# Weight maxima spread by TensorE, a shorter begin, and the softmax rows turned ahead of the convolutions

**Profiler page.** The page is one execution under the profiler, slowest core; times in us unless marked ns, Lnnn a source line. Parts: engine busy times, 40 slices in busy tenths (PEclk is TensorE's granted clock), DMA queues, the critical chain, the costliest instruction groups (busy, mean ns, idle before and its releaser), DMA issues. The chain is left out here.

```text
span 882.4 us, 25418 instructions
## 1 busy us (share of the span) xinstructions
PE 798.0 (90%) x7439; PEld 582.4 (66%) x7440; DVE 640.0 (73%) x1626; ACT 476.2 (54%) x1055; POOL 361.1 (41%) x401
## 2 busy tenths in 40 slices
PE   3998966687577999999999999999999999999994
PEld 1554533263433788877777777777777777777773
DVE  4666744748996798887777777777777777777773
ACT  1555433504154455556666666666666666666662
POOL 6001000200103233334566666666666666666652
PEclk9999987876588999999999999999999999999998
DMA  8999922797502233333444454444444444444441
GB/s 219 272 315 323 315 51 73 202 285 158 164 0 55 80 86 89 86 93 109 110 113 112 112 112 112 112 112 111 112 112 111 110 110 110 110 111 112 111 112 23
DMA packets 98707, 115.21 MB, mean 131 GB/s; under 512 B 13072, under 2 KB 71808, under 8 KB 98528
## 3 DMA queue, kind: packets, MB, share of 16 engines
q1 hardware_dynamic: 80352, 97.56, 39.3%
q0 software_dynamic: 17536, 16.91, 11.9%
q10 hardware_dynamic: 768, 0.07, 0.1%
HBM read 39.74 MB, written 27.77 MB: 77 GB/s over the span
## 5 line engine op out<-in xcount | busy, mean ns | idle before, releaser
L1716 PE MATMUL ps<-w2hl,x_ring 128*128 x1848 | 339.3, 326 | 0.0
L1359 DVE SCALAR_TENSOR_TENSOR x_ring<-ps,x_ring 128x512 f16<-128x512 f32 x462 | 297.2, 685 | 17.4 <-ACT x_ring L830 13.9
L830 ACT ACTIVATE x_ring<-ps 128x512 f16<-128x512 f32 x462 | 250.7, 594 | 108.1 <-PE ps L1695 105.5
L633 POOL DMA_INDIRECT stage<-pay_rows,row_id x146 | 143.0, 980 | 256.4 <-PE ps L1695 189.4
L1716 PEld LDWEIGHTS ps<-w2hl,x_ring 128*128 128x128 f16 x1848 | 171.0, 98 | 90.9 <-issue 1.0
L647 POOL DMA_INDIRECT out_rows<-x_ring,row_out x146 | 182.8, 1252 | 58.3 <-issue 42.5
L1720 PE MATMUL ps<-w2hl,x_ring 128*128 x1848 | 190.9, 247 | 1.0 <-DVE x_ring L1359 1.0
L1720 PEld LDWEIGHTS ps<-w2hl,x_ring 128*128 128x128 f16 x1848 | 159.9, 98 | 31.5 <-DVE x_ring L1359 1.6
L1695 PE MATMUL ps<-c,x_ring 96*128 96x128 f16 x1848 | 142.6, 220 | 0.5 <-DVE c L1352 0.5
L836 ACT ACTIVATE x_ring<-ps,scl 128x192 f32<-128x192 f32 x146 | 61.5, 421 | 116.0 <-PE ps L1720 116.0
L1695 PEld LDWEIGHTS ps<-c,x_ring 96*128 96x128 f16 x1848 | 120.8, 98 | 1.0 <-issue 0.8
(11 more groups left out here) (347 smaller groups left out, 701.6 us busy)
## 6 DMA issues: line engine op xcount, KB each, us to landing
x_ring<-a_room SPq DMA_DIRECT2D x231, 192.0 KB
x_ring<-in_x SPq DMA_DIRECT2D x7, 1536.0 KB, 11.9
out_rows<-zero SPq DMA_DIRECT2D x14, 768.0 KB, 8.8
stage<-in_moe_w SPq DMA_DIRECT2D x13, 768.0 KB, 8.1
a_room<-in_moe_w SPq DMA_DIRECT2D x8, 768.0 KB, 9.3
x_ring<-in_moe_w SPq DMA_DIRECT2D x5, 768.0 KB, 12.3
stage<-pay_rows,row_id POOLq DMA_INDIRECT x146, 2.8
out_rows<-x_ring,row_out POOLq DMA_INDIRECT x146, 2.3
```

The lines of the kernel that those rows point to most:

```text
L633: g.indirect_dma_start(crow[:, n % CR, :], None, pay[:, :], bass.IndirectOffsetOnAxis(ap=row_id[:, n:n + 1], axis=0)).then_inc(g_in[n % CR ...
L830: a.activation(hh[:, m % 2, 4 * half:4 * half + 4, :].rearrange("p j q -> p (j q)"), ps[:, 2 + 2 * (m % 2) + half, :], ACT.Relu).then_inc( ...
L1359: last = v.scalar_tensor_tensor(hl[:, m % 2, 4 * half:4 * half + 4, :].rearrange("p j q -> p (j q)"), ps[:, 2 + 2 * (m % 2) + half, :], 0. ...
L1716: t_.matmul(ps[:, 6 + b % 2, 0:2 * D], hh[:, m % 2, j, :], w, start=k == 0 and j == 0, stop=False)
```

**Old kernel.**

| what | value |
|---|---|
| time, median of 3 runs | 880.82 us (879.3 to 884.31) |
| profiled execution, its own time | 884.13 us |
| its span | 882.4 us |
| TensorE busy | 798.0 us, 90% of the span |
| VectorE busy | 640.0 us, 73% |
| ScalarE busy | 476.2 us, 54% |
| GpSimd busy | 361.1 us, 41% |

**Reference program.**

```python
w = softmax(weight, axis=-1)                      # 8 heads x 7 taps
x = causal_conv(x, w)                             # per head: 24 columns, 7 taps along the sequence
logits = x @ phi                                  # soft mixture, 8 experts x 4 slots
d = exp(logits - logits.max(0)); d /= d.sum(0) + 1e-9
slot_in = d.T @ x                                 # 32 slots
slot_out[e] = relu(slot_in[e] @ w1[e]) @ w2[e]
c = softmax(logits, axis=1)
x = c @ slot_out
noisy = x @ w_gate + log1p(exp(x @ w_noise)) * noise
# top 2 of 8 experts for each row, softmax over the two
out[rows of e] += gate * (relu(x[rows] @ t_w1[e]) @ t_w2[e])
```

**Modification.** Three things are done at once. The maximum of the weights across partitions goes from GpSimd to a TensorE matmul that spreads the 128 values over a free stretch of a convolution's PSUM bank (`w2_spread`), and a VectorE reduction of it (`w2_gather`); the last such maximum, of the slot matrices, goes the same way. At the begin the taps are loaded first and on another queue, the first rows come in two parts, the banded matrices are built for even heads and then odd heads from taps that are not yet normalised, and the normalisation is applied as the convolution's results leave PSUM; the noise is loaded later and turned behind the loop, and most writes of zeros to the output are issued later. In each step the softmax rows are turned directly behind the convolved rows, VectorE centres them ahead of the weights' maxima and low halves, and a step's row sums are taken one step later. Declarations of semaphores are left out below.

```diff
...
             "p (a t d) -> p a t d", a=2, t=CH)
-        noise_raw = xc[0:T, 1, :, :].rearrange("p t d -> p (t d)")[:, 0:P * E]
+        noise_raw = a3_f[0:T, 2 * FJ * D:2 * FJ * D + P * E]
         xt = gate_room[0:DC, 0:2 * ST * P].rearrange("p (c x) -> p c x", c=2)
...
+        def spread_bank(u):
+            return cv_bank(u + 2, 2) if u + 2 < 2 * NSB else xt_bank(STEPS - 1, 0)
+
         def sc(i, n=P):
...
         x_in = [sem(f"x_in{i}") for i in range(2)]
+        x0_in = sem("x0_in")
         tail_in = [sem(f"tail_in{i}") for i in range(2)]
...
                     sp.wait_ge(cv_ps, 8 * (i - 1))
-                sp.dma_start(x_ring[:, i % 2, :, :], x_v[:, i * CH:(i + 1) * CH, :]).then_inc(x_in[i % 2], 16)
+                for a in ((0, ST) if i == 0 else (0,)):
+                    n = ST if i == 0 else CH
+                    sp.dma_start(x_ring[:, i % 2, a:a + n, :], x_v[:, i * CH + a:i * CH + a + n, :]
+                                 ).then_inc(x_in[i % 2] if a == 0 else x0_in, 16)
...
+            sp.dma_start(w_all[:, :, :].rearrange("p h k -> p (h k)"),
+                         weight.rearrange("h k -> (h k)").partition_broadcast(P)).then_inc(w_in, 16)
             load_x(0)
...
             load_tail(0)
-            sp.dma_start(noise_raw, noise_v).then_inc(noise_in, 16)
             load_x(1)
...
             load_w1(4)
+            load_x(3)
+            load_tail(3)
+            sp.dma_start(noise_raw, noise_v).then_inc(noise_in, 16)
             sp.wait_ge(consts, 1)
             for k in range(3):
-                zero_out(k)
-            load_x(3)
-            load_tail(3)
-            for k in range(3, 7):
                 zero_out(k)
...
             load_t2(4)
-            for k in range(7, 11):
+            for k in range(3, 6):
                 zero_out(k)
...
             load_t2(6)
-            for k in range(11, T // 8 + 1):
-                zero_out(k)
             load_x(6)
...
             load_t2(7)
+            for k in range(6, T // 8 + 1):
+                zero_out(k)
             sp.wait_ge(cv_ps, 8 * (NSB - 1))
...
             step(g.tensor_copy(ident16[:, :], ident[:, :]))
+            step(g.memset(slot_in[:, :, :], 0.0))
             step(g.memset(sel[:, :], 0.0))
...
             for u in range(STEPS + 1):
-                if u in MAX_AT:
-                    k = MAX_AT[u]
-                    e = T2_ORDER[k]
-                    pool.wait_ge(part_max, k + 1)
-                    g.partition_all_reduce(w2g[:, e:e + 1], w2m[:, e:e + 1], P, RMAX).then_inc(max_all, 1)
                 if u in (2, 6):
...
                                     ALU.mult).then_inc(c_ready, 1)
-            pool.wait_ge(part_max, E + 1)
-            g.partition_all_reduce(sc(SC_L1G), sc(SC_L1M), P, RMAX).then_inc(max_all, 1)
-
-
             pool.wait_ge(gate_inv, 1)
...
             a = nc.scalar
-            act.dma_start(w_all[:, :, :].rearrange("p h k -> p (h k)"),
-                          weight.rearrange("h k -> (h k)").partition_broadcast(P)).then_inc(w_in, 16)
             act.dma_start(phi_s[:, :, :], phi_v).then_inc(phi_in, 16)
+            act.wait_ge(taps_ready, 1)
+            a.activation(w_all[:, :, :], w_all[:, :, :], ACT.Exp).then_inc(w_exp, 1)
             with nc.allow_non_contiguous_dma(reason="gate weights, 6 KB each"):
...
                 act.dma_start(gw[:, :, E:2 * E], w_noise.rearrange("(c d) e -> d c e", c=2)).then_inc(phi_in, 16)
-            act.wait_ge(w_cent, 1)
-            a.activation(w_all[:, :, :], w_all[:, :, :], ACT.Exp).then_inc(w_exp, 1)
-            act.wait_ge(band_ready, 1)
-            for q in (1, 3):
-                n = min(32 + PAD, P - 32 * q)
-                a.activation(toep[32 * q:32 * q + 32, :, 32 * q:32 * q + n], band[32 * q:32 * q + 32, :, 0:n], ACT.Copy
-                             ).then_inc(toep_ready, 1)
+            for r in range(2):
+                act.wait_ge(taps_ready, r + 2)
+                for q in (1, 3):
+                    n = min(32 + PAD, P - 32 * q)
+                    a.activation(toep[32 * q:32 * q + 32, r::2, 32 * q:32 * q + n], band[32 * q:32 * q + 32, r::2, 0:n],
+                                 ACT.Copy).then_inc(toep_ready[r], 1)
+            act.wait_ge(taps_ready, 4)
...
                 a.activation(xc[:, r // 2 % 2, :, h * GRP:(h + 1) * GRP],
-                             ps[:, cv_bank(r, g), 0:COLS].rearrange("p (t d) -> p t d", d=GRP), ACT.Copy
-                             ).then_inc(cv_act, 1)
+                             ps[:, cv_bank(r, g), 0:COLS].rearrange("p (t d) -> p t d", d=GRP), ACT.Copy,
+                             scale=w_st[:, 1, h:h + 1]).then_inc(cv_act, 1)
...
                     conv_out(r, g)
-            for k in range(2):
-                act.wait_ge(nz_ps, k + 1)
-                a.activation(noise_s[:, :, 4 * k:4 * k + 4].rearrange("p t e -> p e t"),
-                             ps[:, 6 + k, 0:4 * T].rearrange("p (e t) -> p e t", e=4), ACT.Copy).then_inc(nz_ready, 1)
             for u in range(STEPS + 1):
...
                         conv_out(u + 2, g)
+            for k in range(2):
+                act.wait_ge(nz_ps, k + 1)
+                a.activation(noise_s[:, :, 4 * k:4 * k + 4].rearrange("p t e -> p e t"),
+                             ps[:, 4 + k, 0:4 * T].rearrange("p (e t) -> p e t", e=4), ACT.Copy).then_inc(nz_ready, 1)
             act.wait_ge(cv_ps, 8 * NSB)
...
             v.memset(toep, 0.0)
-            step(v.memset(slot_in[:, :, :], 0.0))
             step(v.memset(band[:, :, :], 0.0))
...
             v.tensor_tensor(w_all[:, :, :], w_all[:, :, :], w_st[:, 0, :].unsqueeze(2).to_broadcast([P, H, TAPS]),
-                            ALU.subtract).then_inc(w_cent, 1)
+                            ALU.subtract).then_inc(taps_ready, 1)
             dve.wait_ge(w_exp, 1)
+            for r in range(2):
+                for k in range(TAPS):
+                    last = v.copy_predicated(band[:, r::2, :], is_tap[:, k, :].unsqueeze(1).to_broadcast([P, H // 2, 32 + PAD]),
+                                             w_all[:, r::2, k:k + 1].to_broadcast([P, H // 2, 32 + PAD]))
+                    if k + 1 < TAPS:
+                        step(last)
+                last.then_inc(taps_ready, 1)
+                dve.wait_ge(taps_ready, r + 2)
+                for q in (0, 2):
+                    n = 32 + PAD
+                    v.tensor_copy(toep[32 * q:32 * q + 32, r::2, 32 * q:32 * q + n], band[32 * q:32 * q + 32, r::2, 0:n]
+                                  ).then_inc(toep_ready[r], 1)
             step(v.tensor_reduce(w_st[:, 1, :], w_all[:, :, :], AX.X, ALU.add))
             step(v.tensor_scalar(w_st[:, 1, :], w_st[:, 1, :], EPS, None, ALU.add))
-            step(v.reciprocal(w_st[:, 1, :], w_st[:, 1, :]))
-            step(v.tensor_tensor(w_all[:, :, :], w_all[:, :, :], w_st[:, 1, :].unsqueeze(2).to_broadcast([P, H, TAPS]),
-                                 ALU.mult))
-            for k in range(TAPS):
-                last = v.copy_predicated(band[:, :, :], is_tap[:, k, :].unsqueeze(1).to_broadcast([P, H, 32 + PAD]),
-                                         w_all[:, :, k:k + 1].to_broadcast([P, H, 32 + PAD]))
-                if k + 1 < TAPS:
-                    step(last)
-            last.then_inc(band_ready, 1)
-            dve.wait_ge(band_ready, 1)
-            for q in (0, 2):
-                n = 32 + PAD
-                v.tensor_copy(toep[32 * q:32 * q + 32, :, 32 * q:32 * q + n], band[32 * q:32 * q + 32, :, 0:n]
-                              ).then_inc(toep_ready, 1)
+            v.reciprocal(w_st[:, 1, :], w_st[:, 1, :]).then_inc(taps_ready, 1)
+            dve.wait_ge(taps_ready, 4)
...
                 dve.wait_ge(cv_ps, 4 * r + g + 1)
-                v.tensor_copy(xc[:, r // 2 % 2, :, h * GRP:(h + 1) * GRP],
-                              ps[:, cv_bank(r, g), 0:COLS].rearrange("p (t d) -> p t d", d=GRP)).then_inc(cv_dve, 1)
+                v.tensor_scalar(xc[:, r // 2 % 2, :, h * GRP:(h + 1) * GRP],
+                                ps[:, cv_bank(r, g), 0:COLS].rearrange("p (t d) -> p t d", d=GRP),
+                                w_st[:, 1, h:h + 1], None, ALU.mult).then_inc(cv_dve, 1)
...
-            def w2_scale(k):
-
-                e = T2_ORDER[k]
-                dve.wait_ge(max_all, k + 1)
+            def w2_gather(u):
+
+                e = T2_ORDER[MAX_AT[u - 1]]
+                dve.wait_ge(max_ps, MAX_AT[u - 1] + 1)
+                if u + 2 < 2 * NSB:
+                    dve.wait_ge(cv_ps, 4 * (u + 2) + 3)
+                step(v.tensor_reduce(w2g[:, e:e + 1], ps[:, spread_bank(u), COLS:BANK], AX.X, ALU.max))
+
+            def w2_scale(u):
+
+                e = T2_ORDER[MAX_AT[u - 1]]
                 step(v.tensor_scalar(w2g[:, e:e + 1], w2g[:, e:e + 1], TINY, None, ALU.max))
...
                     v.tensor_copy(xt[:, 0, BANK:2 * BANK], ps[0:DC, xt_bank(u, 1), :]).then_inc(xt_dve, 1)
```

(79 more changed lines are left out.)

**Forecast.** The prediction took undisturbed loop steps as bound by TensorE and long ones by VectorE's wait for GpSimd's maximum. It summed 880.8 - 28 (loop) - 4 (begin) + 2 (noise and loads) = 851 us, range 842 to 864 us.

**Effect.** The kernel now needs 2.8% less time.

The changed kernel took 856.09 us (854.81 to 857.05, four runs) against 880.06 us (876.97 to 884.31, four runs): a ratio of 0.9723, with a 95% interval of 0.968 to 0.9767. That is 24.0 us less between the medians. The two profiled executions lie 27.1 us apart in their spans (882.4 and 855.3 us), because that of before was the longest of its runs, about 4 us above their median, and that of after 1 us above its own; sums read from the two traces have to meet the 27.1 us.

A forecast was written before the change was run, and what follows sets the result against it.

The forecast's parts named there:

- The wait for the maximum: In the loop's long steps, VectorE stands before the weights' scale until GpSimd delivers the maximum, 4.93 us in one case.
- The centring ahead of the weights: In each loop step, centring put ahead of the long weight operations ends its waits; part of the 28 us loop gain.
- Steps of 7.9 us: In the loop, eleven steps near 7.9 us each, 87 us together, from an undisturbed TensorE-bound step of 7.95 us.
- The first step and the last two: At the loop's ends, 6 us for the first step and 12 us for two short steps without convolutions.
- some tenths a step: In loop steps, cost of the spread matmul, its reduction and turned rows waiting for exponentials, replacing waits for the centring.
- 28 us for the loop: From first turning to last column maximum, the 14 steps fall from 133.6 to 105 us, about 28 us less.
- 4 us for the begin: Before the loop, half the heads, earlier taps and no normalisation ahead save 3 to 5 us, counted as 4.
- the 2 us held back: About 1 us for noise turned behind the loop, 1 to 2 us for loads behind late zero writes; 2 added.
- The strongest way to the other side: In the loop, TensorE awaits exponentials every step, clock falls, steps reach 10 us or more; about 890 us, slower chance 0.02.

**Why the prediction was right, and which term was mis-sized.**

With only the multiply moved from GpSimd to VectorE in the kernel before, and the all-reduce left where it was, the all-reduce began 0.1 us behind its input, the changes of configuration in the loop were gone, the loop fell from 133.6 to 113.7 us and the time from 880.57 to 864.67 us. One step of that loop was 3.6 us longer than its neighbours, because TensorE stood for input rows; without that it would have taken about 110 us, an estimate from these two numbers, as long as with the spread matmul. So it is the alternation that cost the time, and not that the maximum was on GpSimd. With only the maxima given back to GpSimd in the changed kernel, 17.5 of the 23.6 us came back and the time was 872.88 us. The Trainium skill, page "GPSIMD Engine Reference", section "2.1 Instruction dispatch", says that the first call of newly loaded code costs about 6 us that no instruction of the profile shows. The shortest idle times here agree, 5.8 to 6.1 us before an all-reduce; before the multiply none was under 7.1 us, and it comes back at every change, not only at a first call. That it is the loading of code, rather than something else in the change of configuration, no run here shows.

**The wait for the maximum, taken as the bound of the long steps: right.** So was the second half of it, that TensorE's clock falls in these steps. Before, TensorE stood up to 5.7 us in one of them, and the granted clock was 0.80 on the mean of 110 to 160 us, a mix of the two levels of 1.2 and 2.4 GHz; after, it is 1.00 to the end of the loop. The five steps lost 23.4 us, more than VectorE's waits in them (17.0 us), because TensorE's own work in them became shorter too: it was busy for 43.0 us before and 36.9 us after, 6.1 us less, though a spread matmul was added in each. Sixteen slot matmuls that took 1.51 us there before take 0.86 us after.

**The centring ahead of the weights, counted as a part of the gain: wrong.** With the old order put back alone (the softmax rows turned behind the first convolution, the centring behind the weights' maxima and low halves) the kernel took 855.05 us against 856.09 us, no difference by the intervals, and its loop was 1.9 us shorter in the trace. Once the maximum comes in time there is no long wait for the centring; turning the rows earlier only moves TensorE's short waits from the centring (5.0 us over the loop) to the exponentials (4.4 us, and 1.9 us for the centring left). With the maxima given back to GpSimd, the loop of the changed kernel took 127.5 us against 133.6 before. Of these 6.1 us a part may be due to the new order, and a part to VectorE asking for the maximum half a step later; no run separates them.

**Steps of 7.9 us: the term that was mis-sized.** The forecast took the eleven steps with convolutions for 87 us; they took 91.8 us (26.78 to 118.61). The first step and the last two were forecast at 6 and 12 us and took 6.2 and 12.0 us, so the whole loop was 110.0 instead of 105 us. The step of 7.95 us was read from a step that had neither a maximum nor a scale (the three short VectorE operations that make the weights' scale from the maximum). A step without either takes 8.0 us after. One with the spread matmul, which hands the 128 partial maxima to VectorE, takes 0.23 us more, in seven steps (1.6 us in all); one that begins behind a scale takes 0.34 us more, in six steps (2.0 us in all); the rest is in the 8.0 us.

The 2.0 us are shown: VectorE reduces the spread values and makes the scale ahead of the column maximum on which the exponentials hang, and with the three operations of the scale moved behind it the loop was 2.2 us shorter. The reduction is needed for this cost too, as with the maxima on GpSimd, without the reduction but with the scale at the same place, such steps took 8.0 us. Most of the rest belongs to the new order and not to the spread matmul by itself: with the old order put back, a step takes 7.88 us with the spread matmul or without it, and the eleven steps took 89.1 us, 2.7 us less. So the forecast that these costs, "some tenths a step", would stand "in place of the waits that go" failed: the waits for the centring that went were as short as the costs that came.

**Why the total came nearer than its terms.** The forecast took off 28 us for the loop and 4 us for the begin and held back 2 us, 30 us in all; the two traces differ by 27.1 us. The loop gave 4.4 us less than forecast and the begin 0.4 us less, and the 2 us held back were not needed, which by luck made up for 2 of these 4.8 us. The other 2 us or so of the 5 us between the forecast of 851 us and the 856.09 us measured lie between traces and medians: the trace of before is the longest run of its kernel.

**The begin: right in size, with a part left out.** 3 to 5 us were forecast from a faster building of the banded matrices, and the loop begins 3.6 us earlier. The matrices of the even heads are filled in 2.58 us, where all heads took 3.69 us, and the first convolution begins at 9.87 instead of 13.42 us. But before, the matrices were there at 13.25 us and the wait ended with the input rows, so by this trace a faster matrix alone would have gained about 0.2 us there; the new order of loads and the first rows in two parts, which the forecast did not count, seem to have been needed as well. No run tests the two apart. The three other kernels with the new begin, in which only the loop was altered, start their loops at 19.35 to 20.93 us; the run with the old begin and the moved multiply starts at 22.77 us. One trace of each therefore gives this term to within about 1.5 us; on the mean of all six the new begin is 3.4 us shorter.

**2 us held back for the noise turned behind the loop and for loads behind the late writes of zeros: not needed.** From the last column maximum to the end it is 724.6 us before and 724.7 us after. The noise, turned behind the loop, sits in a time in which TensorE waits for the last column maximum anyway: the matmul behind it starts 0.2 us after its input. The later writes of zeros seem even to have served: with the multiply alone moved, and the old order of loads, TensorE stood 2.58 us for input rows asked for behind such writes, in a loop that was otherwise nearly as fast.

**The strongest way to the other side did not come.** That case had TensorE wait for the exponentials in every step, its clock fall through the loop and the steps come to 10 us or more. TensorE does wait for them in thirteen of the fourteen steps, but for about 0.15 to 0.5 us; no step is over 8.6 us and the granted clock stays at 1.00.

**What to carry to other kernels.**

Where GpSimd alternates between an all-reduce and ordinary operations, read the start-to-start times and the idle time marked "issue" before them, and not the instructions' own durations: here a pair of 0.38 and 0.61 us took 13.7 to 17.4 us. Either leave it only one kind, which here was a small edit and gave most of the gain of the loop, or do the maximum across partitions by a TensorE matmul with the identity (0.2 us of TensorE here) and a VectorE reduction (0.28 us). Size the steps that remain from the step that has the new work in it, and look at what stands ahead of the operation on which the next engine hangs.

**What the runs showed of the hardware that was not expected.**

GpSimd's idle times marked "issue" between the two kinds, thirteen of them in the loop of the kernel before, were 5.8 to 9.2 us in both directions (7.20 us before the multiply at 106.22 us, 9.17 us before the all-reduce at 116.00 us), but for two before a multiply of 9.5 and 11.4 us, in part of which its input was not yet made. With the multiply gone from GpSimd only the first all-reduce had such a pause (9.83 us); the idle time of the other seven ended with the input. And a short fill of memory on the same engine, in the same stretch, brought no such pause: the one at 49.96 us followed the all-reduce at 49.70 us at once.

The same begin started its loop at 19.35, 19.56, 20.59 and 20.93 us in four traces, a spread of 1.6 us; a difference of that size between two single traces says nothing by itself.
